# One signal per f-tile from the first product, and four 384-column operations on ScalarE instead of two of 768

## What was changed

first_product raises its semaphore s_h after each of the two f-tiles, not once after both. ScalarE's front waits for the first signal, computes both terms of the first tile (bank 0), waits for the second, and computes both terms of the second tile (bank 1): four operations of 384 columns where there were two of 768. The signal to VectorE, s_tsw, still comes once, after all four. The wait for s_g, which frees mw and mt, now stands ahead of the waits for s_h.

```diff
             def front(v, j):
                 n = v * NP + j
-                act.wait_ge(s_h, n + 1)
                 if not (isinstance(v, int) and v == 0 and j < 2):
                     act.wait_ge(s_g, LEAD + n - 1)
-                f(pair(mw, j), H2, ACT.Abs, scale=coef[:, 6:7])
-                f(pair(mt, j), H2, ACT.Identity, scale=coef[:, 3:4], bias=coef[:, 2:3]).then_inc(s_tsw, 1)
+                for i in range(2):
+                    act.wait_ge(s_h, 2 * n + i + 1)
+                    half = 2 * (j % 2) + i
+                    f(mw[:, half, :], H2[:, i, :], ACT.Abs, scale=coef[:, 6:7])
+                    ins = f(mt[:, half, :], H2[:, i, :], ACT.Identity, scale=coef[:, 3:4], bias=coef[:, 2:3])
+                ins.then_inc(s_tsw, 1)
...
                     for k in range(KT):
                         ins = mm(PB[:, B_H[i % 2], 0:BLK], win_sb[:, k, i * 128:(i + 1) * 128], xT[:, h, k, :],
                                  start=(k == 0), stop=(k == KT - 1))
-                ins.then_inc(s_h, 1)
+                    ins.then_inc(s_h, 1)
```

## What the kernel has to compute

```python
h = x @ w_in                    # 3072 x 384 @ 384 x 2048
h2 = h * h
h3 = h2 * h
P = a[0] + a[1] * h + a[2] * h2 + a[3] * h3
Q = 1.0 + np.abs(b[0]) * np.abs(h) + np.abs(b[1]) * h2
g = P / (Q + 1e-06)
return (g @ w_out).astype(np.float32)
```

## Where the time went without the edit

| | before |
|---|---|
| time, median of 3 (lowest to highest) | 1240.47 us (1239.83 to 1243.27) |
| the profiled execution: its own time, and its span | 1237.57 us, 1235.6 us |
| TensorE busy, share of the span | 1077.7 us, 87% |
| VectorE busy | 639.1 us, 52% |
| ScalarE busy | 555.6 us, 45% |
| mean granted TensorE clock | 0.969 |

### Profiler output for the unedited kernel

One profiled execution on the slowest core, in us unless ns is written; L12 is line 12 of the kernel. 1 busy time (PEld: TensorE's weight loads), 2 busy tenths in 40 slices (PEclk: granted clock), 3 DMA queues, 4 the chain that ended last, 5 costly groups with the idle time before them and its releaser, 6 DMA issues.

```text
span 1235.6 us, 15766 instructions
## 1 busy us (share of the span) xinstructions
PE 1077.7 (87%) x5282; PEld 778.4 (63%) x5283; DVE 639.1 (52%) x1084; ACT 555.6 (45%) x754; POOL 161.7 (13%) x112
## 2 busy tenths in 40 slices
PE   0079799999999799999999999988098999999996
PEld 0078766667667466667567676544076777777775
DVE  4735359789789578779689745454201111111111
ACT  4443367687587377587587454554110001001000
POOL 3212002012112011112112000000000000000000
PEclk9999989999999989999899999999599999999999
DMA  9431601511701701701700700300656554554553
GB/s 300 93 81 39 135 1 39 97 39 40 154 1 39 156 1 39 149 6 39 154 1 1 169 31 1 122 1 19 214 200 223 186 178 144 188 178 144 188 178 121
DMA packets 61780, 126.22 MB, mean 102 GB/s; under 512 B 4867, under 2 KB 47508, under 8 KB 61328
## 3 DMA queue, kind: packets, MB, share of 16 engines
q1 hardware_dynamic: 37472, 55.94, 20.4%
q10 hardware_dynamic: 20912, 60.00, 14.2%
q0 software_dynamic: 3328, 9.47, 2.0%
HBM read 95.40 MB, written 11.83 MB: 87 GB/s over the span
## 4 chain that ended last, share of the span: by engine, by line
PE 63%; DVE 19%; issue 7%; ACT 6%; DMA 3%; SPq 1%; DVEq 0%; ACTq 0%; POOL 0%; POOLq 0%
PE PB L1362 16%; PE PB L1497 12%; PE PB L1484 12%; PE PB L1375 10%; PE PB L1281 3%; PE PB L1302 3%; DVE mw L1067 3%; PE PB L1317 2%; DVE mt L1068 2%; DVE ST L860 2%; PE PB L1313 2%; ACT mt L580 2%; PE PB L1449 2%; PE PB L1332 1%; DVE mt L1070 1%
## 5 line engine op out<-in xcount | busy, mean ns | idle before, releaser
L1362 PE MATMUL PB<-xT,win_sb 128*128 128x384 f32 x768 | 274.2, 509 | 13.8 <-DVE mt L1070 13.7
L1375 PE MATMUL PB<-wout_sb,g_sb 128*128 128x392 f32 x768 | 270.0, 502 | 4.6 <-DVE g_sb L1078 4.6
L1362 PEld LDWEIGHTS PB<-xT,win_sb 128*128 128x128 f32 x768 | 147.2, 198 | 111.0 <-DVE mt L1070 17.8
L1375 PEld LDWEIGHTS PB<-wout_sb,g_sb 128*128 128x128 f32 x768 | 144.8, 194 | 101.9 <-DVE g_sb L1078 6.1
L1497 PE MATMUL PB<-ST,tmp 128*128 x448 | 151.8, 492 | 15.3 <-issue 15.3
L1484 PEld LDWEIGHTS PB<-im_sb,win_sb 128*128 128x128 f32 x1344 | 156.1, 194 | 8.3 <-issue 1.1
L1484 PE MATMUL PB<-im_sb,win_sb 128*128 128x128 f32 x1344 | 156.3, 277 | 0.8 <-ACT im_sb L580 0.8
L1497 PEld LDWEIGHTS PB<-ST,tmp 128*128 128x128 f32 x448 | 82.8, 190 | 73.8 <-issue 21.8
L1067 DVE SCALAR_TENSOR_TENSOR mw<-mw,coef,PB 128x768 f32<-128x768 f32 x64 | 64.5, 1008 | 106.9 <-ACT mt L580 106.9
L580 ACT ACTIVATE tmp<-PB 128x512 f32<-128x512 f32 x28 | 16.7, 597 | 225.3 <-PE PB L1484 225.3
L580 ACT ACTIVATE mw<-PB,coef 128x768 f32<-128x768 f32 x64 | 57.5, 898 | 118.0 <-PE PB L1362 117.7
(11 more groups left out here) (168 smaller groups left out, 1320.1 us busy)
## 6 DMA issues: line engine op xcount, KB each, us to landing
win_sb<-w ACTq DMA_DIRECT2D x30, 1536.0 KB, 6.3
ST<-tmp SPq DMA_DIRECT2D x48, 193.5 KB, 5.1
ST<-tmp SPq DMA_DIRECT2D x48, 192.0 KB, 7.9
ST<-w ACTq DMA_DIRECT2D x4, 1536.0 KB, 9.5
ST<-w SPq DMA_DIRECT2D x4, 1536.0 KB, 9.5
re_sb<-xs ACTq DMA_DIRECT2D x29, 193.0 KB, 2.6
re_sb<-re_t SPq DMA_DIRECT2D x8, 576.0 KB, 5.2
im_sb<-im_t SPq DMA_DIRECT2D x8, 576.0 KB, 7.0
```

The costliest lines, as they stand in the source:

```text
L1362: ins = mm(PB[:, B_H[i % 2], 0:BLK], win_sb[:, k, i * 128:(i + 1) * 128], xT[:, h, k, :], start=(k == 0), stop=(k == KT - 1))
L1375: ins = mm(PB[:, B_X2[t], 0:DM + E], g_sb[:, i % NG, t * 128:(t + 1) * 128], wout_sb[:, i, :], start=(i == 0), stop=(i == NF - 1))
```

## On the chip

New time over old: 0.995, so faster.

| | before | after |
|---|---|---|
| time, median (lowest to highest), 8 executions each | 1239.61 us (1237.37 to 1243.27) | 1233.79 us (1231.01 to 1235.0) |
| ratio to before, 95% interval | | 0.995 (0.9936 to 0.9964) |
| the profiled execution: its own time, and its span | 1237.57 us, 1235.6 us | 1233.87 us, 1232.1 us |
| ScalarE busy | 555.6 us | 583.4 us |
| mean granted TensorE clock | 0.969 | 0.967 |

The change makes the kernel faster by 5.8 us, half a per cent.

What follows compares the result with a forecast made beforehand. TensorE was taken to bound the mixture almost everywhere, except the last unit's rounds, bound by a loop of product, ScalarE, VectorE and next product. 1240.5 - 6.4 (last unit) - 3 (beside attention) = 1231 us, between 1225.5 and 1238.

Steps and rivals of the forecast that it cites:

- The term of 0.8 us a round: Last unit's loop: two 384-column operations left behind the product take about 1.0 us instead of 1.82 us, cutting 0.8 us.
- TensorE then is the bound there: Last unit's rounds: the 0.8 us cut falls just short of TensorE's 0.89 us idle time, so TensorE becomes the bound.
- the 6.3 us in all: TensorE's waits over seven rounds at the last unit, said to nearly vanish, for 5.6 us.
- the term put at 6.4 us: Last unit: 5.6 us from waits over seven rounds, plus 0.8 us on the last round's uncovered way to its g.
- the seven waits of the prediction: TensorE's waits in seven rounds at the last unit, 6.3 us, said to nearly vanish for 5.6 us.
- The added work on ScalarE: ScalarE, each round: some 0.1 us more work, mostly in its idle time.
- The 3 us from the units beside attention: Units with attention: six recorded waits, 7.4 us, may each shrink by 0.8 us; other things may take over; 3 us counted.
- The price named for the other side: Units with attention: ScalarE late, 0.2 us in each of 56 rounds, plus lower clock; 11 us back, 1242 us; slower 0.06.
- the fall of 9.4 us: Whole kernel: 6.4 us from the last unit and 3 us beside attention, taken off 1240.5 us.

## Afterwards

### Why the prediction held, and which of its terms were off

The main cause of the measured 5.8 us is the last unit of the mixture, which runs with no attention beside it: its rounds got 0.64 us shorter each. There the prediction said that a loop binds (product, ScalarE's two terms, VectorE's three reads, next product), and that reading the first bank under the second half of the product shortens it. The trace shows that: TensorE's idle time a round fell from 0.89 to 0.25 us, a round from 8.97 to 8.33 us, and from VectorE's first read in the round ahead of that unit to the copy of its result it took 76.21 us (782.80 to 859.01) instead of 80.95 us (783.81 to 864.76). That is 4.7 us of a measured fall of 5.8 us (1239.61 to 1233.79 us, ratio 0.995, 0.9936 to 0.9964). Another 0.64 us is the same saving in the round ahead of that unit, where TensorE's wait fell from 0.98 to 0.34 us. With the two-step read in the last unit alone the kernel kept a ratio of 0.9972 and 0.9976 in two comparisons (1236.64 beside 1240.62 us, 1235.9 beside 1238.65 us), and its trace has the same rounds of 8.33 us. With it in every unit but the last it was level with before, 0.9999 (0.9985 to 1.0013), and the last unit had its old rounds of 8.97 us.

**The term of 0.8 us a round was too large.** It put two operations of 384 columns at about 1.0 us, by plain copies of 0.47 us in the rows. The terms with coefficient operands took 0.58 and 0.66 us, and to VectorE's start it was 1.18 us; the saving was 0.64 us. For the same reason the step "TensorE then is the bound there" missed: 0.25 us of idle time stayed in each round, and 1.8 us of the 6.3 us in all. So the term put at 6.4 us gave 5.4 us in the trace: 4.7 us in the last unit and 0.64 us in the wait ahead of it, which the seven waits of the prediction include. The Trainium skill, "ScalarE: Activation LUTs", section "What ACT_TABLE_LOAD costs", gives an activation 186 ns plus 0.833 ns a column, and about 93 ns more for each pointer operand; an estimate from these figures is 599 ns for the operation with one such operand and 692 ns for the one with two, and the trace, with 577 and 668 ns, agrees within 4%. By the same figures a copy with no such operand is estimated at 506 ns, and the trace has 0.47 us, 7% less.

**The added work on ScalarE was put too low.** The prediction had some 0.1 us a round; it was 0.43 us (583.4 - 555.6 us over 64 rounds). It cost nothing in the last unit, where half of the work lies under the product.

**The 3 us from the units beside attention failed.** The prediction took each of their waits to shrink by 0.8 us. In the trace they stayed: 7.4 us before, 6.1 us after, 7.8 us in a second trace of the same changed kernel, and the longest is 1.8 us in each. Over the same stretch the second product's waits for g grew from 1.8 us to 3.8 and 2.6 us. The kernel before already shows why, here ahead of a wait of 1.78 us that ends at 412.51 us:

```profile
409.53 1.01 DVE L1067 SCALAR_TENSOR_TENSOR mw<-mw,coef,PB 128x768 f32<-128x768 f32 x1
...
412.51 5.56 PE L1362 MATMUL PB<-xT,win_sb 128*128 128x384 f32 x12 [1.78 <-DVE mt L1070]
```

ScalarE's last term ended at 405.85 us (404.87 + 0.98 in the same trace), and VectorE reads 3.7 us later, with no idle time ahead of it; at all six such places it reads 1.3 to 3.7 us after ScalarE's last term. The timeline of the changed kernel at the same place:

```profile
404.80 0.67 ACT L580 ACTIVATE mt<-PB,coef 128x384 f32<-128x384 f32 x1
405.36 0.49 ACT L580 ACTIVATE xT<-PB 128x384 f32<-128x384 f32 x1
405.69 1.35 DVE L857 SCALAR_TENSOR_TENSOR tmp<-ST,k_sb 128x1152 f32<-128x1152 f32 x1
...
410.09 0.18 DVE L1179 TENSOR_TENSOR oh<-efall,small 128x24 f32<-128x24 f32 x1
410.19 1.01 DVE L1070 SCALAR_TENSOR_TENSOR mw<-mw,coef,PB 128x768 f32<-128x768 f32 x1
...
413.16 7.19 PE L1365 MATMUL PB<-xT,win_sb 128*128 128x384 f32 x12 [1.78 <-DVE mt L1073]
```

ScalarE's last term is there at 405.47, but VectorE works through the next unit's preparation and the routing and reads the banks at 410.19, with no idle time ahead of it. A wait that names VectorE's read as its releaser can't be shortened from ScalarE when VectorE comes late by itself. Over the 56 rounds beside attention ScalarE's last term ended on average 0.33 us sooner behind the product (1.78 instead of 2.11 us), and VectorE's first read began only 0.13 us sooner (2.49 instead of 2.62 us).

**The price named for the other side, ScalarE later by 0.2 us in each round beside attention, was not met on average, but the sensitivity was real.** ScalarE did come late in some of these rounds (its last term ended over 2 us behind the product in 12 of 56, before and after), but the average fell. With the same four operations and no early signal, so that VectorE's read came 0.39 us later in the last unit (2.21 instead of 1.82 us) and 0.55 us later on average beside attention, the kernel took 1252.09 us beside 1240.62 us, ratio 1.0092 (1.0064 to 1.012). In its trace the last unit was 2.8 us longer and the stretch beside attention 12.1 us. So being late there cost much, while being early brought little: the early signal is what makes the split worth having. By which waits a late read costs so much, no run takes apart.

In sum the prediction's 1231 us stood against 1233.8 us. The mechanism in the last unit was right, the one beside attention was not, and the fall of 9.4 us was too large for the 5.8 us measured. Part of the nearness is luck: the prediction started from 1240.5 us, and eight executions of the kernel before have a median of 1239.6 us.

**What stays open.** On one chip the whole change (ratio 0.9951, 0.9936 to 0.9966) beat the last unit alone (0.9976, 0.9967 to 0.9984) by 3.7 us, although the other 56 rounds by themselves measured as nothing. In the traces 0.64 us of this is the wait ahead of the last unit, and 1.7 us is the last second product. That product runs its first part at half clock and takes 5.9 us instead of 4.2 us, after TensorE has stood idle for 2.1 or 2.7 us, in all three traces of kernels with the change in part and in none of the other four, where the idle time ahead of it is as long. Whether it does so in their other executions the runs don't tell. If it does, it costs each of the partial kernels 1.7 us; their gains are then some 5.2 us for the last unit and 1.8 us for the other 56 rounds (estimates: 0.0028 and 0.0001 of 1240.6 us, and 1.7 us on top of each), and the sum, 7.0 us, and the whole change's 6.2 us (0.005 of 1240.6 us) agree within the intervals. So the rounds beside attention may have given some 2 us, the 0.64 us ahead of the last unit among them; beyond that 0.64 us this is not shown. The Trainium skill, "TensorE: Matmul & The Clock Gate", section "What's actually happening", says that what sets the clock gate is free-running and "doesn't reset when your kernel starts", and that for this reason the number of slow matmuls at a kernel's start varies from run to run. No run here shows such a variation for this product: the whole change had it at full clock in both of its traces, and the last unit alone at half clock in both.

### What to carry to other kernels

Where an engine reads two banks that another fills one after the other, signal each bank, and cost the narrow operations by rows with the same kinds of operands, since the fixed part decides what is left of the gain. Ask for each wait whether its releaser was itself waiting or busy with other work: only the waits whose whole chain goes through the shortened step shrink. A change of a few us in a span with stretches at two clocks has to be read between fixed events and by the part that it touches, with the clock of each part beside it.

### What the runs showed of the hardware

- Halving the columns of a PSUM read on ScalarE cut an operation from 898 to 577 ns and from 984 to 668 ns, not to half; four in a row took 2.21 us to VectorE's start, two wide ones 1.82 us.
- ScalarE's read of bank 0 while TensorE filled bank 1 was not slowed, and neither was TensorE: 0.58 and 0.66 us under the product, the same after it, and the product took 4.11 to 4.14 us with and without such a read. The Trainium skill, "PSUM — Partial Sum Buffer", section "Summary: rules for kernel authors", asks for a different bank in such a read; the trace agrees that this is enough here.
- The same twelve matmuls of the second product took 4.22 us, at a granted clock of 1.00, or 5.9 us, with their first part at 0.51, after the same 2.1 us of idle time.
